# A scan and two matrix layers on one core: six equal pairs of tiles in place of one narrow and five full ones, and three orders moved

## The chip, the cores and the metric

One NeuronCore of a Trainium2 chip runs the whole kernel. Its engines work side by side, each through its own list of instructions: TensorE multiplies matrices, VectorE and ScalarE do elementwise work, GpSimd a few sums, and SyncE starts most transfers between HBM and the on-chip memory SBUF. They meet through semaphores alone. The metric is the time of one execution on the device, in microseconds; smaller is better.

## The reference

A gated scan over 6080 tokens of 256 features is followed by two layers with 2048 hidden features each. The first has a leaky activation, the second ELU.

```python
sig = 1.0 / (1.0 + np.exp(-f_logit))
f = lower_bound + (1.0 - lower_bound) * sig
for t in range(S):                       # S = 6080, D = 256
    h = f[:, t] * h + (1.0 - f[:, t]) * x[:, t]
    y[:, t] = h
h = y @ w_in                             # 256 x 2048
g = np.maximum(0.01 * h, h)
x2 = g @ w_out                           # 2048 x 256
h = x2 @ w_in2
g = np.where(h > 0.0, h, np.exp(np.minimum(h, 0.0)) - 1.0)
out = g @ w_out2
```

## The kernel before

Features lie on the 128 partitions, tokens along the free axis. Two neighbouring tiles of tokens form a pair; there are six pairs (`PAIRS`), and each is visited once in each layer, so twelve visits r = 0 to 11 (`R`). Before, the tiles of pair 0 are 480 tokens wide (`N0`) and all others 512 (`BANK`), the width of one PSUM bank. Between the layers the result goes to HBM (`mid`) and comes back.

Each fp32 operand is held as a high and a low part (`x_hi`, `x_lo`, `w_in_hi` and so on), and each product is three matmuls: high by high, high by low, low by high. Each matmul loads its own 128 x 128 weights.

The first visit works on 16 units (`unit_up`, `unit_down`) with the plain eight block products. All later visits (r = 1 to 11) use Strassen's scheme in the form with seven products per 2 x 2 block: `A11, A12, S1, S2, S4, S3, A22`, of which S1 to S4 are sums of weight blocks and T1 to T4 sums of data blocks (`t_sums`). Such a visit has eight steps (`H`), one for each 256 hidden features, and steps count through, s = 0 to 87; `pair_of(s)` gives the visit r and the step p within it. A step has 7 products of 3 matmuls and four down products (`down11`, `down12`, `down22`, `down21`) of 6, so 45 matmuls; TensorE does the down products of step s - 1 in between the products of step s.

Around them ScalarE copies partial sums out of PSUM (`snap1`, `snap5`, `snap2`), takes the activations and casts g to its high part (`split11`, `split_w` for the two blocks 12 and 22 together, `split21`). VectorE adds the other partial sums (`add11`, `add12`, `add22`), finishes activations and subtracts the high part to get the low one (the functions of the same names, `split11`, `split_w`, `split21`). TensorE's `down12` waits for VectorE's `split_w`, product S2 for ScalarE's `snap1`, product A22 for VectorE's `add22`.

While one visit runs, the next pair is made ready by `extra(s)`: in the first layer ScalarE's `tanh` and VectorE's `forget` (the gate), `scan_input`, `scan`, `t_sums` and the splits, each at a given p. All orders are written out by hand, engine by engine, in `step`, `last_step` and `extra`; each engine takes its list strictly in that order. ScalarE's step 0 also copies two sums of the first visit out (`copy_sums`) and splits a weight block (`split_w_in`).

Of the kernel before, what the change touches and what calls it, by code (L numbers as in the profile page):

```python
# [5 lines left out]
BANK = 512  # L6


def bass_gated_scan__leaky_mlp__elu_mlp(
# [20 lines left out]
    D, S = xT.shape  # L30
# [3 lines left out]
    PAIRS = -(-S // (2 * BANK))  # L34
    N0 = (S - (PAIRS - 1) * 2 * BANK) // 2
    R = 2 * PAIRS
# [7 lines left out]
    DMA = 16  # L44
# [9 lines left out]
    def width(r):  # L54
        return N0 if r % PAIRS == 0 else BANK

    def tokens(r, t):
        q, n = r % PAIRS, width(r)
        start = 0 if q == 0 else 2 * N0 + (q - 1) * 2 * BANK
        return slice(start + t * n, start + (t + 1) * n)  # L60
# [31 lines left out]
    with ctx:  # L92
# [138 lines left out]
        def _(sp):  # L231
# [102 lines left out]
            for k in range(K):  # L334
                sp.wait_ge(y_copied[1][k], R)
            sp.dma_start(out_h[:, :, tokens(R - 1, 1)], result[:, 1, :, :]).then_inc(stored, DMA)
            sp.wait_ge(y_copied[0][0], R)
            sp.dma_start(out_h[:, 0, tokens(R - 1, 0)], result[:, 0, 0, :]).then_inc(stored, DMA)
            sp.wait_ge(y_copied[0][1], R)
            sp.dma_start(out_h[:, 1, tokens(R - 1, 0)], result[:, 0, 1, :]).then_inc(stored, DMA)  # L340
            sp.wait_ge(stored, (2 * R + 1) * DMA)
# [19 lines left out]
        def _(sc):  # L361
# [190 lines left out]
            def copy_last(n):  # L552
                sc.wait_ge(last_sums, 1)
                sc.wait_ge(stored, 2 * DMA * (R - 1))
                nc.scalar.copy(result[:, 0, 0, 0:n], y_ps[0][0][:, 0:n]).then_inc(y_copied[0][0], 1)
# [12 lines left out]
            def extra(s):  # L568
# [12 lines left out]
                if r + 1 < PAIRS:  # L581
                    if p == 0:
                        tanh(r + 1, 0)
                        tanh(r + 1, 1)
# [91 lines left out]
            copy_sums(R - 1, 1, 1)  # L676
            copy_last(BANK)

        @block.vector
        def _(ve):  # L680
# [188 lines left out]
            def extra(s):  # L869
# [12 lines left out]
                if r + 1 < PAIRS:  # L882
                    if p == 0:
                        forget(r + 1, 0)
# [30 lines left out]
            def step(s):  # L915
                before = s - 1
                if before >= LEAKY_STEPS:
                    act_w(before)
                add11(s)
                if before >= 0:  # L920
                    split_w(before)
                if before >= LEAKY_STEPS:
                    act21(before)
# [65 lines left out]
            def last_step(s):  # L989
                act_w(s - 1)  # L990
                add11(s)
                act21(s - 1)
                add12(s)
                split_w(s - 1)
                add22(s)
                split21(s - 1)
# [39 lines left out]
            last_step(STEPS - 1)  # L1036
            copy_last(BANK)

# [197 lines left out]
```

## Time and profile before

| | |
|---|---|
| Time, median of 3 runs | 1024.21 us (1023.88 to 1025.13) |
| Profiled execution: time, span | 1024.29 us, 1022.5 us |
| TensorE (PE) busy | 1013.8 us, 99%, 4374 matmuls, 30 of them to warm up |
| VectorE (DVE) busy | 819.4 us, 80% |
| ScalarE (ACT) busy | 613.1 us, 60% |
| Granted clock of TensorE | 1.00 over the whole span |
| Moved by DMA | 42.41 MB, mean 41 GB/s |

Times are from the span's start. A matmul's row runs from its start to the modelled end of its results, and the next matmul starts well before that end; so the distance from start to start, not the duration, is what a matmul costs. In a row, the letters and the L number name the engine and the line of the kernel, then come the operation, what is written and read, and the shape; a bracket gives the idle time ahead and what ended it.

### The profile page before, as it was taken

Reading aid. Unit: us, or ns where it says so; the run is one execution under the profiler, and the core shown is the slowest. Engines: PE = TensorE matmul, PEld = TensorE weight load, DVE = VectorE, ACT = ScalarE, POOL = GpSimd, SP = SyncE. Lnnn points to the kernel's source line nnn. Section 1 sums busy time; section 2 is a strip of 40 time slices with the busy share of each in tenths; the row PEclk is TensorE's granted clock in tenths of the full one; section 3 lists DMA queues with packets and bytes.
Section 4 is the critical chain, followed back from the end, with each engine's and each line's share of the span. In section 5 each row is a group of like instructions: output and inputs, shape, how many; then the busy total and the mean of one; then the engine's idle time right before and its main releaser. Section 6 shows DMA issues by size and latency. Waiting matters only on the chain.

```text
span 1022.5 us, 12438 instructions
## 1 busy us (share of the span) xinstructions
PE 1013.8 (99%) x4374; PEld 817.9 (80%) x4374; DVE 819.4 (80%) x1066; ACT 613.1 (60%) x949; POOL 47.5 (5%) x69
## 2 busy tenths in 40 slices
PE   9999999999999999999999999999999999999998
PEld 6888788788788888888888888888888888888886
DVE  7674887788787788788889888888888888888775
ACT  6664545545544644556676767676666767666664
POOL 0231200000000000022200000000000000000000
PEclk9999999999999999999999999999999999999999
DMA  6412100200300300103130110020011011001001
GB/s 201 145 31 99 54 1 18 107 1 1 124 0 1 106 19 1 60 11 103 42 114 1 42 39 1 1 82 1 1 42 42 1 42 42 0 1 42 1 1 41
DMA packets 24830, 42.41 MB, mean 41 GB/s; under 512 B 2240, under 2 KB 13504, under 8 KB 24768
## 3 DMA queue, kind: packets, MB, share of 16 engines
q1 hardware_dynamic: 24192, 41.36, 11.8%
q8 instruction: 34, 0.56, 0.2%
q10 hardware_dynamic: 576, 0.26, 0.1%
q14 instruction: 28, 0.23, 0.1%
HBM read 29.16 MB, written 12.45 MB: 41 GB/s over the span
## 4 chain that ended last, share of the span: by engine, by line
PE 96%; DVE 2%; ACT 1%; issue 1%; ACTq 0%; DVEq 0%
PE y_ps L1059 17%; PE y_ps L1061 17%; PE y_ps L1060 17%; PE a_ps L1050 8%; PE a_ps L1052 8%; PE a_ps L1051 8%; PE c_ps L1050 4%; PE c_ps L1052 4%; PE c_ps L1051 4%; PE b_ps L1050 2%; PE b_ps L1052 2%; PE b_ps L1051 2%; PE a_ps L1081 1%; PE a_ps L1082 1%; PE a_ps L1083 1%
## 5 line engine op out<-in xcount | busy, mean ns | idle before, releaser
L1059 PE MATMUL y_ps<-g_hi,w_out_hi 128*128 128x512 f32 (+1 forms) x760 | 299.1, 394 | 1.1 <-DVE g_lo L854 0.9
L1060 PE MATMUL y_ps<-g_lo,w_out_hi 128*128 128x512 f32 (+1 forms) x760 | 298.3, 392 | 0.0
L1061 PE MATMUL y_ps<-g_hi,w_out_lo 128*128 128x512 f32 (+1 forms) x760 | 298.3, 392 | 0.0
L1059 PEld LDWEIGHTS y_ps<-g_hi,w_out_hi 128*128 128x128 f32 x760 | 142.7, 188 | 36.8 <-DVE g_lo L854 3.0
L1061 PEld LDWEIGHTS y_ps<-g_hi,w_out_lo 128*128 128x128 f32 x760 | 142.8, 188 | 32.7
L1060 PEld LDWEIGHTS y_ps<-g_lo,w_out_hi 128*128 128x128 f32 x760 | 142.8, 188 | 32.1
L522 ACT CAST g_hi<-e 128x1024 fp32r<-128x1024 f32 (+1 forms) x87 | 91.1, 1047 | 107.2 <-DVE e L840 106.0
L1050 PE MATMUL a_ps<-x_hi,w_in_hi 128*128 128x512 f32 (+1 forms) x352 | 138.7, 394 | 1.7 <-ACT c L462 1.2
L1051 PE MATMUL a_ps<-x_lo,w_in_hi 128*128 128x512 f32 (+1 forms) x352 | 138.5, 394 | 0.0
L1052 PE MATMUL a_ps<-x_hi,w_in_lo 128*128 128x512 f32 (+1 forms) x352 | 138.5, 394 | 0.0
L792 DVE TENSOR_TENSOR c<-c,b_ps 128x512 f32<-128x512 f32 (+1 forms) x88 | 60.3, 685 | 66.7 <-PE b_ps L1052 56.0
L854 DVE TENSOR_TENSOR g_lo<-e,g_hi 128x1024 fp32r<-128x1024 f32 (+1 forms) x87 | 106.0, 1218 | 5.7 <-ACT g_hi L522 1.0
L467 ACT COPY c<-c_ps 128x512 f32<-128x512 f32 (+1 forms) x88 | 51.5, 585 | 74.3 <-PE c_ps L1052 74.3
L483 ACT ACTIVATE e<-c 128x1024 f32<-128x1024 f32 (+1 forms) x48 | 50.5, 1053 | 75.1 <-DVE c L797 70.6
L850 DVE TENSOR_TENSOR g_lo<-e,g_hi 128x512 fp32r<-128x512 f32 (+1 forms) x87 | 60.9, 700 | 30.6 <-ACT g_hi L511 30.5
L797 DVE TENSOR_TENSOR c<-c,c_ps 128x512 f32<-128x512 f32 (+1 forms) x88 | 60.3, 686 | 30.1 <-PE c_ps L1052 29.5
L1050 PEld LDWEIGHTS a_ps<-x_hi,w_in_hi 128*128 128x128 f32 x352 | 66.1, 188 | 18.0 <-ACT c L462 1.7
L1052 PEld LDWEIGHTS a_ps<-x_hi,w_in_lo 128*128 128x128 f32 x352 | 66.1, 188 | 15.4
L1051 PEld LDWEIGHTS a_ps<-x_lo,w_in_hi 128*128 128x128 f32 x352 | 66.1, 188 | 15.3
L1050 PE MATMUL c_ps<-x_hi,w_in_hi 128*128 128x512 f32 (+1 forms) x176 | 69.4, 394 | 0.0
L1052 PE MATMUL c_ps<-x_hi,w_in_lo 128*128 128x512 f32 (+1 forms) x176 | 69.3, 394 | 0.0
L1051 PE MATMUL c_ps<-x_lo,w_in_hi 128*128 128x512 f32 (+1 forms) x176 | 69.2, 393 | 0.0
(108 smaller groups left out, 1474.5 us busy)
## 6 DMA issues: line engine op xcount, KB each, us to landing
f_in<-f_logitT SPq DMA_DIRECT2D x10, 512.0 KB, 5.0
x_in<-xT SPq DMA_DIRECT2D x10, 512.0 KB, 6.2
mid<-result SPq DMA_DIRECT2D x10, 512.0 KB, 3.5
x_in<-mid SPq DMA_DIRECT2D x5, 1024.0 KB, 5.0
outT<-result SPq DMA_DIRECT2D x9, 512.0 KB, 2.7
w_in_raw<-w_in SPq DMA_DIRECT2D x32, 128.0 KB, 2.6
result<-w_out SPq DMA_DIRECT2D x8, 256.0 KB, 4.6
w_out_raw<-w_out SPq DMA_DIRECT2D x8, 256.0 KB, 2.8
```

Of the source, the lines that this page charges most:

```text
L467: nc.scalar.copy(c[:, 2, cols(s)], c_ps[:, cols(s)]).then_inc(snap5_ready, 1)
L522: nc.scalar.copy(g_of(s)[0][:, 1:3, cols(s)], e[:, 1:3, cols(s)]).then_inc(hi_w_ready, 1)
L792: nc.vector.tensor_tensor(c[:, 0, cols(s)], c[:, 0, cols(s)], b_ps[:, cols(s)], ALU.add).then_inc(c11_ready, 1)
L797: nc.vector.tensor_tensor(c[:, 1, cols(s)], c[:, 1, cols(s)], c_ps[:, cols(s)], ALU.add).then_inc(c12_ready, 1)
L850: nc.vector.tensor_tensor(g_of(s)[1][:, 0, cols(s)], e[:, 0, cols(s)], f32_view(g_of(s)[0][:, 0, cols(s)]), ALU.subtract).then_inc(g11_rea ...
L854: nc.vector.tensor_tensor(g_of(s)[1][:, 1:3, cols(s)], e[:, 1:3, cols(s)], f32_view(g_of(s)[0][:, 1:3, cols(s)]), ALU.subtract).then_inc(g ...
L1050: nc.tensor.matmul(out, w_in_hi[:, p, at], hi, start=start, stop=False, skip_group_check=not start)
L1051: nc.tensor.matmul(out, w_in_hi[:, p, at], lo, start=False, stop=False, skip_group_check=not start)
L1052: return nc.tensor.matmul(out, w_in_lo[:, p, at], hi, start=False, stop=True, skip_group_check=not start)
L1059: nc.tensor.matmul(out, w_out_hi[:, p, at], hi, start=(p == 0 and j == 0), stop=False)
L1060: nc.tensor.matmul(out, w_out_hi[:, p, at], lo, start=False, stop=False)
L1061: last = nc.tensor.matmul(out, w_out_lo[:, p, at], hi, start=False, stop=(p == H - 1 and j == 1))
```

## The change

The widths of the six pairs come from a list: 506 for pairs 0 to 3 and 508 for pairs 4 and 5, which again makes 6080 tokens. The gates of the pair with index 2 (two `tanh` on ScalarE, the first `forget` on VectorE) move from step p = 0 of visit 1 to its step p = 1; for later pairs they stay at p = 0. VectorE takes `split_w` of step 0 ahead of `add11` of step 1, in that one step. In the last step VectorE takes `add22` ahead of `split_w` of the step before.

```diff
-    N0 = (S - (PAIRS - 1) * 2 * BANK) // 2
+    NARROW = S // (2 * PAIRS) // 2 * 2
+    WIDER = (S - 2 * PAIRS * NARROW) // 4
+    WIDTHS = [NARROW + (2 if PAIRS - WIDER <= q else 0) for q in range(PAIRS)]
+    assert 2 * sum(WIDTHS) == S
+    N0 = WIDTHS[0]
...
     def width(r):
-        return N0 if r % PAIRS == 0 else BANK
+        return WIDTHS[r % PAIRS]
...
-        start = 0 if q == 0 else 2 * N0 + (q - 1) * 2 * BANK
+        start = 2 * sum(WIDTHS[:q])
...
                 if r + 1 < PAIRS:
-                    if p == 0:
+                    if p == (1 if r == 1 else 0):
                         tanh(r + 1, 0)
                         tanh(r + 1, 1)
...
                 if r + 1 < PAIRS:
-                    if p == 0:
+                    if p == (1 if r == 1 else 0):
                         forget(r + 1, 0)
                     if p == 1:
                         scan_input(r + 1, 0)
...
                 if before >= LEAKY_STEPS:
                     act_w(before)
-                add11(s)
+                if before != 0:
+                    add11(s)
                 if before >= 0:
                     split_w(before)
+                if before == 0:
+                    add11(s)
...
                 add12(s)
+                add22(s)
                 split_w(s - 1)
-                add22(s)
                 split21(s - 1)
```

The last stores and the last copy out of PSUM take the width of the last pair in place of a whole bank.

On ScalarE, this stands at steps 0 and 1 before, from the second of step 0's two copies out of PSUM on (L565). L373 is the weight split, L427 the two tanh, L522 the cast of `split_w(0)`, L493 the activation of block 21, L462 the copy `snap1(1)`:

```order
L565 COPY result<-y_ps_1 128x480
L373 CAST w_in_hi<-w_in_raw 128x512
L427 ACTIVATE f_in<-f_in 128x1024 x2
L522 CAST g_hi<-e 128x1024
L493 ACTIVATE e<-a_ps 128x512
L462 COPY c<-a_ps 128x512
```

And after the change, where all line numbers are 4 higher (L431 the tanh, L526 the cast of `split_w`, L466 the copy):

```order
L569 COPY result<-y_ps_1 128x506
L377 CAST w_in_hi<-w_in_raw 128x512
L526 CAST g_hi<-e 128x2x506
L497 ACTIVATE e<-a_ps 128x506
L466 COPY c<-a_ps 128x506
L537 CAST g_hi<-e 128x506
L471 COPY c<-c_ps 128x506
L476 COPY c<-a_ps 128x506
L515 CAST g_hi<-e 128x506
L431 ACTIVATE f_in<-f_in 128x1012 x2
L526 CAST g_hi<-e 128x2x506
```

The two tanh have moved behind six operations of step 1, ahead of that step's own large cast.

On VectorE, this stands at steps 0 and 1 before, from the leaky function of step 0 on (L840). L727 is `forget`, L792 `add11(1)`, L854 `split_w(0)`:

```order
L840 SCALAR_TENSOR_TENSOR e<-c 128x1024
L685 TENSOR_TENSOR w_in_lo<-w_in_raw,w_in_hi 128x512
L727 TENSOR_SCALAR f_in<-f_in,f_scale,f_shift 128x1024
L792 TENSOR_TENSOR c<-c,b_ps 128x512
L854 TENSOR_TENSOR g_lo<-e,g_hi 128x1024
L830 SCALAR_TENSOR_TENSOR e<-c 128x512
```

And after (L731 `forget`, L796 `add11(1)`, L858 `split_w(0)`, L741 `scan_input`):

```order
L844 SCALAR_TENSOR_TENSOR e<-c 128x2x506
L689 TENSOR_TENSOR w_in_lo<-w_in_raw,w_in_hi 128x512
L858 TENSOR_TENSOR g_lo<-e,g_hi 128x2x506
L796 TENSOR_TENSOR c<-c,b_ps 128x506
L834 SCALAR_TENSOR_TENSOR e<-c 128x506
L862 TENSOR_TENSOR g_lo<-e,g_hi 128x506
L854 TENSOR_TENSOR g_lo<-e,g_hi 128x506
L801 TENSOR_TENSOR c<-c,c_ps 128x506
L806 TENSOR_TENSOR c<-c,a_ps 128x506
L844 SCALAR_TENSOR_TENSOR e<-c 128x2x506
L731 TENSOR_SCALAR f_in<-f_in,f_scale,f_shift 128x1012
L741 SCALAR_TENSOR_TENSOR x_in<-f_in,x_in 128x1012
```

The split has changed places with the sum, and the first gate now stands at the end of step 1, right ahead of the first `scan_input`.

On VectorE in the last step, this stands before, from the activation of block 21 on (L845). L797 is `add12`, L854 `split_w(s - 1)`, L802 `add22`:

```order
L845 SCALAR_TENSOR_TENSOR e<-a_ps,e 128x512
L797 TENSOR_TENSOR c<-c,c_ps 128x512
L854 TENSOR_TENSOR g_lo<-e,g_hi 128x1024
L802 TENSOR_TENSOR c<-c,a_ps 128x512
L858 TENSOR_TENSOR g_lo<-e,g_hi 128x512
```

And after:

```order
L849 SCALAR_TENSOR_TENSOR e<-a_ps,e 128x508
L801 TENSOR_TENSOR c<-c,c_ps 128x508
L806 TENSOR_TENSOR c<-c,a_ps 128x508
L858 TENSOR_TENSOR g_lo<-e,g_hi 128x2x508
L862 TENSOR_TENSOR g_lo<-e,g_hi 128x508
```

The sum of block 22 now stands ahead of the split of the step before.

## Rows read from the trace of the kernel before

**Rows 1.** The page's busy times by engine, us (share of the span), instructions.
```profile
PE 1013.8 (99%) x4374; PEld 817.9 (80%) x4374; DVE 819.4 (80%) x1066; ACT 613.1 (60%) x949; POOL 47.5 (5%) x69
```

**Rows 2.** The page's chain that ended last, shares of the span.
```profile
PE 96%; DVE 2%; ACT 1%; issue 1%; ACTq 0%; DVEq 0%
```

**Rows 3.** Windows: us, busy (xcount) of PE, PEld (weight loads), DVE, ACT, POOL; clock; DMA.
```profile
13.38:23.40 10.02, 10.02 (x47) 8.62 (x46) 8.00 (x11) 7.01 (x13) 0.00 (x0) 1.00 0.30 92
542.44:591.94 49.50, 49.50 (x226) 42.08 (x225) 42.82 (x60) 34.10 (x54) 0.00 (x0) 1.00 0.07 22
612.62:990.62 378.00, 378.00 (x1621) 304.11 (x1620) 318.56 (x432) 251.92 (x388) 0.00 (x0) 1.00 0.06 20
113.51:176.24 62.73, 62.73 (x271) 50.87 (x270) 52.95 (x65) 31.12 (x48) 3.53 (x4) 1.00 0.02 5
```

**Rows 4.** Timeline of steps 0 and 1: start us, duration us, engine, line, operation.
```profile
101.29 2.02 ACT L427 ACTIVATE f_in<-f_in 128x1024 f32<-128x1024 f32 x2
...
103.20 1.04 ACT L522 CAST g_hi<-e 128x1024 fp32r<-128x1024 f32 x1
...
103.63 0.40 PE L1052 MATMUL c_ps<-x_hi,w_in_lo 128*128 128x512 f32 x1
104.13 0.60 ACT L493 ACTIVATE e<-a_ps 128x512 f32<-128x512 f32 x1
104.62 0.59 ACT L462 COPY c<-a_ps 128x512 f32<-128x512 f32 x1
...
105.25 0.69 DVE L792 TENSOR_TENSOR c<-c,b_ps 128x512 f32<-128x512 f32 x1 [2.04 <-ACT c L462]
105.27 0.50 PE L1050 MATMUL a_ps<-x_hi,w_in_hi 128*128 128x512 f32 x1 [1.24 <-ACT c L462]
...
105.83 0.40 PE L1052 MATMUL a_ps<-x_hi,w_in_lo 128*128 128x512 f32 x1
105.85 1.22 DVE L854 TENSOR_TENSOR g_lo<-e,g_hi 128x1024 fp32r<-128x1024 f32 x1
...
107.13 0.50 PE L1059 MATMUL y_ps<-g_hi,w_out_hi 128*128 128x512 f32 x1 [0.90 <-DVE g_lo L854]
```

**Rows 5.** Groups by line and shape, VectorE: xcount | busy us, mean ns | idle.
```profile
L854 DVE TENSOR_TENSOR g_lo<-e,g_hi 128x1024 fp32r<-128x1024 f32 x79 | 96.7, 1224 | 4.1
...
L854 DVE TENSOR_TENSOR g_lo<-e,g_hi 128x960 fp32r<-128x960 f32 x8 | 9.3, 1158 | 1.6 <-ACT g_hi L522 1.0
```

**Rows 6.** Timeline: the head, and two short stalls of TensorE.
```profile
3.92 0.60 ACT L387 ACTIVATE f_in<-f_in 128x480 f32<-128x480 f32 x1
...
10.46 0.49 PE L1081 MATMUL a_ps<-x_hi,w_in_hi 128*128 128x480 f32 x1 [0.41 <-DVE w_in_lo L690]
...
23.62 0.37 PE L1083 MATMUL c_ps<-x_hi,w_in_lo 128*128 128x480 f32 x1
24.07 0.49 PE L1059 MATMUL y_ps<-g_hi,w_out_hi 128*128 128x480 f32 x1
...
535.90 0.37 PE L1052 MATMUL a_ps<-x_hi,w_in_lo 128*128 128x480 f32 x1
536.39 0.49 PE L1059 MATMUL y_ps<-g_hi,w_out_hi 128*128 128x480 f32 x1
```

**Rows 7.** Timeline of the last step, VectorE and TensorE.
```profile
1005.14 0.69 DVE L797 TENSOR_TENSOR c<-c,c_ps 128x512 f32<-128x512 f32 x1 [1.06 <-PE c_ps L1052]
...
1005.75 1.22 DVE L854 TENSOR_TENSOR g_lo<-e,g_hi 128x1024 fp32r<-128x1024 f32 x1
...
1006.73 0.40 PE L1061 MATMUL y_ps<-g_hi,w_out_lo 128*128 128x512 f32 x1
1006.88 0.68 DVE L802 TENSOR_TENSOR c<-c,a_ps 128x512 f32<-128x512 f32 x1
...
1007.62 0.50 PE L1050 MATMUL a_ps<-x_hi,w_in_hi 128*128 128x512 f32 x1 [0.49 <-DVE c L802]
```

**Rows 8.** DMA issues: KB each, median us from issue to landing.
```profile
f_in<-f_logitT SPq DMA_DIRECT2D x4, 240.0 KB, 4.7
```

More of the change, by code:

```diff
@@ L335, in _ @@
                 sp.wait_ge(y_copied[1][k], R)
-            sp.dma_start(out_h[:, :, tokens(R - 1, 1)], result[:, 1, :, :]).then_inc(stored, DMA)
+            sp.dma_start(out_h[:, :, tokens(R - 1, 1)], result[:, 1, :, 0:width(R - 1)]).then_inc(stored, DMA)
             sp.wait_ge(y_copied[0][0], R)
-            sp.dma_start(out_h[:, 0, tokens(R - 1, 0)], result[:, 0, 0, :]).then_inc(stored, DMA)
+            sp.dma_start(out_h[:, 0, tokens(R - 1, 0)], result[:, 0, 0, 0:width(R - 1)]).then_inc(stored, DMA)
             sp.wait_ge(y_copied[0][1], R)
-            sp.dma_start(out_h[:, 1, tokens(R - 1, 0)], result[:, 0, 1, :]).then_inc(stored, DMA)
+            sp.dma_start(out_h[:, 1, tokens(R - 1, 0)], result[:, 0, 1, 0:width(R - 1)]).then_inc(stored, DMA)
             sp.wait_ge(stored, (2 * R + 1) * DMA)
@@ L676, in _ @@
             copy_sums(R - 1, 1, 1)
-            copy_last(BANK)
+            copy_last(width(R - 1))
         @block.vector
@@ L1036, in _ @@
             last_step(STEPS - 1)
-            copy_last(BANK)
+            copy_last(width(R - 1))
         @block.tensor
```

## The prediction

> **What bounds the kernel now.** I read the page's first lines first: TensorE is busy for 1013.8 us, 99% of the span [rows 1], and the chain that ended last is TensorE's for 96% [rows 2]. So the time is the sum of TensorE's own steps plus the places where it stands still. The page's busy time hides both (a matmul's row overlaps the next one's), so I went on to two other views.
>
> First the windows, for the pace of one weight load and matmul. I count weight loads, one to each matmul. In 542.44 to 591.94, where tiles are 480 wide, 225 take 49.50 us: 220.0 ns each. In 612.62 to 990.62, at 512, 1620 take 378.00 us: 233.33 ns. Between these two, 32 columns cost 13.33 ns, 0.4167 ns a column, which is one column a cycle at 2.4 GHz (the rows grant the clock 1.00); what is left over a matmul is 20.0 ns in both. But there is a second, quicker pattern: 270 in 62.73 us at 512 is 232.33 ns, and 46 in 10.02 us at 480 is 217.8 ns [rows 3]. The kernel changes pattern only behind a stall.
>
> Then the timeline, for matmuls whose start lies further behind the last one's than that pace. In rows 4, 6 and 7 the reader is to look at the start-to-start distance, and at a matmul that takes 0.49 or 0.50 us in place of about 0.39: that is the first one behind a stall, and its extra 0.10 us is lost too.
>
> **The widths.** Count the matmuls by their tile's width. The first pair's first visit has 384 (16 units of 24), and each other visit 8 steps of 45, that is 360. First pair: 744 matmuls get 26 columns more. The next three pairs, visited twice: 2160 matmuls get 6 fewer. The last two: 1440 get 4 fewer. In columns: 19,344 - 12,960 - 5,760 = +624, and at 0.4167 ns that is **+0.26 us**. Number of matmuls and of weight loads stay the same, so the 20 ns left over change nothing.
>
> This assumes that a width between 480 and 512 lies on the line between them; the trace has no other width. From below, the quicker pattern everywhere: left over are 17.8 ns (480) or 19.0 ns (512) in place of 20.0. From above, 506 and 508 cost as much as 512. I take the line, with the two patterns in about today's shares, since both known widths of the slow pattern give the same 20.0.
>
> **The head.** The first matmul starts at 10.46, and ScalarE's first operation on the first tile at 3.92 [rows 6]. The chain between is tanh, affine, multiply and scan on tiles that grow by 26/480 = 5.4%: at most 0.35 us of 6.54. VectorE's operations grow by 66 ns for 64 columns [rows 5], so each of some eight in the chain grows by about 27 ns: from below 0.2. The loads that feed the chain carry 5.4% more too, beside it. I take the upper end, **+0.35 us**. The tail's tiles shrink by 4 columns: nothing.
>
> On DMA the Trainium skill speaks against the new widths ("DMA: Bandwidth & Descriptors", section "How a descriptor splits into AXI transactions"): a piece that doesn't start on a multiple of 256 bytes has its first transaction begin below it, and the bytes ahead still cost. Rows of 506 floats are 2,024 bytes, so most pieces now start off such a multiple. By that page the first loads, 4.7 us from issue to landing today [rows 8], and the last store might each take some tenths longer, and the sum would be an estimated 0.3 us higher; no run here shows it yet. Loads and stores between the two ends have most of a pair's eight steps of 10.5 us, and hide it.
>
> **The moved gates (steps 0 and 1).** TensorE stands before product S2 of step 1: start to start 103.63 to 105.27, 1.64 - 0.23 = 1.41 us, with the restart 1.51 us. It waits for ScalarE's copy of step 1 (L462). ScalarE came to it late: two tanh of the third pair (101.29, 2.02 us together), then the cast of g (103.20), the leaky function (104.13) and the copy (104.62 to 105.21) [rows 4]. With the tanh gone the cast starts at 101.29; from its start to the copy's end it's 2.01 us today, so the copy ends at 103.30. TensorE comes to S2 at 103.63 + 0.23 = 103.86, and to its weight load at 103.63. The stall goes: **-1.51 us**.
>
> The tanh now stand behind the cast of block 11 of step 1 and ahead of step 1's large cast. That cast needs VectorE's leaky function over both blocks, which needs product S3. Without the stall, S2 begins at 103.86, and its three matmuls and 12 more (six of a down product, three of S4, three of S3) at 0.233 end S3 at about 107.5; two adds of about 0.7 and the leaky function of about 1.2 put the cast at 109.4 at the earliest. The tanh are done by about 108. They cost nothing there; 1.4 us cover them. VectorE gets 0.81 us more in step 1 and as much less in step 0.
>
> **Split before sum (step 1, VectorE).** Next TensorE stands at 105.83 to 107.13 before the down product of block 12: 1.30 - 0.23 + 0.10 = 1.17 us. It waits for the low half of g (L854, 1.22 us from 105.85), which stood behind the sum of block 11, which stood behind the same copy [rows 4]. In the new order the low half starts when the cast ends, 101.29 + 1.04 = 102.33, and is ready at 103.6; TensorE needs it at 104.56. **-1.17 us**, with 0.9 us to spare. Behind it now queues the sum of block 11, from 103.6 instead of 105.25 [rows 4]: earlier than today all the same.
>
> **Last step.** TensorE would take product A22 at 1006.73 + 0.23 = 1006.96, and does at 1007.62 [rows 7]: 0.66, with the restart 0.76 us. It waits for the sum of block 22 (L802, 1006.88), which stands behind the low half (L854, 1.22 us). With the two exchanged, the sum runs from 1005.83 (the end of L797; S3 is through 0.70 us behind S4, whose end let L797 start at 1005.14) to 1006.5, in time. But the low half then ends at about 1007.7, and TensorE wants it at 1006.96 + 0.70 = 1007.66: 0.05 late and a restart of 0.10. So -0.76 + 0.15: **-0.60 us**.
>
> **Small stalls.** At 23.62 to 24.07 TensorE loses 0.45 - 0.22 + 0.11 = 0.34 us, and at 535.90 to 536.39 0.27 + 0.11 = 0.38 [rows 6], both in 480-wide stretches and both for a low half that is late. Wider tiles slow TensorE by 10.8 ns a matmul, more than they slow the chain it waits for: ahead of the first stand 47 matmuls (+0.5 us) against a chain of ScalarE and VectorE, partly on weights that keep their size, of which 5.4% are at most 0.5 and some 0.3 likely; ahead of the second 33 (+0.36) against four double-width operations of at most 0.054 each. I take **-0.25** and **-0.15 us**; the bounds are nothing and -0.72.
>
> **Sum.** 0.26 + 0.35 - 1.51 - 1.17 - 0.60 - 0.25 - 0.15 = -3.07 us, against the profiled execution's own 1024.29 us (span 1022.5), which is 0.08 over the median of 1024.21: **1021.2 us**.
>
> **Rivals.**
> *Coarse widths (slower).* If TensorE's pace went by blocks of 16 or 32 columns, 506 and 508 would cost what 512 costs: 2904 matmuls by 6 x 0.4167 and 1440 by 4 x 0.4167 ns are 9.7 us, so 1030.9 us. For it: both widths measured are multiples of 32. Against: nothing in the rows but the exact 1 column a cycle. It decides the sign from 0.7 ns a matmul on (3.07 / 4344), and makes it slower by over 0.2% from 1.2. A step of four columns (506 as 508) would cost 2.4 us: 1023.6.
> *Stalls that come back.* The third pair's gates, its first input and its second gate are all in VectorE's step 1 now (about 2.8 us beside some 6.6 of the step's own work, in 10.5), and ScalarE's tanh sit ahead of a cast. If the chain there is over 1.4 us later than I have it, TensorE waits a step later for what it waits for now, 2.68 us return: 1023.9.
> *The quick pattern spreads.* Today the quick pattern ends at the stall at 24 us and the slow one holds from 592 on. With the stalls gone, the pattern of the head may hold longer. At about 1 ns a matmul over all of them that's up to 4 us, over three quarters 3: 1018.
>
> **How the numbers follow.** Measurement tells about 0.2% (2.05 us) from no change, so faster means below 1022.16. My forecast 0.57 (its own range 1019.8 to 1023.0: today 31 of 88 steps run in the quick pattern, and none would cost 31 x 45 x 1 ns = 1.4 us, plus 0.4 where the small stalls stay; 0.07 of it lies above the line); quick pattern 0.13; stalls back 0.15; four-column step 0.05; coarse widths 0.10. Faster: 0.50 + 0.13 = 0.63. Same: 0.07 + 0.15 + 0.05 = 0.27. Slower: 0.10. The range goes from the quick pattern's 1018.0 to the returned stalls with the small ones unchanged too (1023.9 + 0.40), 1024.3, and leaves the coarse widths outside.
>
> **What would show it.** In the trace after: 360 weight loads of a 506-wide visit in 83.1 us, 230.8 ns each (233.3 would be the coarse rival, under 230 the quick pattern); no matmul in steps 0 to 2 more than 0.26 us behind the last; the tanh of the third pair between two casts at about 106 us and idle time of ScalarE behind them; the first matmul at about 10.8; at the end at most one stall of some 0.15 us, before the down product rather than before A22. I'd be wrong by the pace of odd widths first of all, since 4344 matmuls multiply it.

## The result, and the profile after

The changed kernel takes 1008.57 us (median of four runs, 1008.38 to 1010.25) beside 1024.67 us (1023.88 to 1026.14) of the kernel before on the same chip: a ratio of 0.9843, 95% interval 0.983 to 0.9856. The forecast was 1021.2 us, its range 1018.0 to 1024.3. The sign was right, the size too small by a factor of five. The profiled execution took 1008.66 us, its span is 1005.8 us, that is 16.7 us less than before.

The page's busy times of the changed kernel, and its chain that ended last, answer to [rows 1, 2]:

```profile
PE 998.9 (99%) x4374; PEld 821.2 (82%) x4374; DVE 817.5 (81%) x1066; ACT 615.3 (61%) x949; POOL 48.1 (5%) x69
...
PE 96%; DVE 3%; DMA 1%; ACT 0%; issue 0%; SPq 0%; DVEq 0%
```

TensorE is still what the time is made of, with the same number of matmuls. So either they come closer together or there is less waiting. The windows of the changed kernel (columns as in [rows 3]) decide it: the first lies in visits at 506, the second and third in visits at 508.

```profile
595.51:666.91 71.40, 71.40 (x317) 59.53 (x315) 63.01 (x87) 48.99 (x75) 0.00 (x0) 1.00 0.09 30
360.35:428.35 68.00, 68.00 (x301) 56.31 (x300) 54.83 (x70) 32.95 (x52) 0.00 (x0) 1.00 0.07 24
845.84:914.51 68.67, 68.67 (x301) 56.31 (x300) 59.19 (x82) 45.46 (x70) 0.00 (x0) 1.00 0.00 1
```

71.40 us for 315 weight loads is 226.67 ns a matmul at 506. At 508 it is 226.67 ns in one visit and 228.89 ns in the other. Before, 512 cost 233.33 or 232.33 and 480 cost 220.0 or 217.8 [rows 3]. At the granted clock of 1.00 (2.4 GHz) these are 544 and 549.3 cycles for 506 and 508, 560 and 557.6 for 512, 528 for 480. The forecast had 230.83 ns for 506 and 231.67 for 508.

From the starts of all 4344 matmuls the 16.7 us divide so (each visit's pace is the mean of its distances under 245 ns; what the longer ones have above it is a stall):

| | before | after | difference | forecast |
|---|---|---|---|---|
| first matmul starts at | 10.46 us | 11.47 us | +1.0 | +0.35 |
| matmuls at their visit's pace | 1002.0 us | 986.4 us | -15.6 | +0.26 |
| stalls with their restarts | 5.5 us | 3.3 us | -2.2 | -3.68 |
| from the last matmul's start to the end | 4.55 us | 4.67 us | +0.1 | 0 |

The stalls of steps 0 and 1 are gone, as forecast. In the timeline of the changed kernel (ScalarE, VectorE, then the weight loads of product S2, L1057 to L1059, and of the first matmul of the next down product, L1066):

```profile
104.92 1.06 ACT L526 CAST g_hi<-e 128x1012 fp32r<-128x1012 f32 x1
...
106.35 0.59 ACT L466 COPY c<-a_ps 128x506 f32<-128x506 f32 x1
...
109.21 1.05 ACT L431 ACTIVATE f_in<-f_in 128x1012 f32<-128x1012 f32 x1
...
106.01 1.21 DVE L858 TENSOR_TENSOR g_lo<-e,g_hi 128x1012 fp32r<-128x1012 f32 x1 [0.25 <-ACT g_hi L526]
107.14 0.68 DVE L796 TENSOR_TENSOR c<-c,b_ps 128x506 f32<-128x506 f32 x1
...
107.11 0.19 PEld L1057 LDWEIGHTS a_ps<-x_hi,w_in_hi 128*128 128x128 f32 x1
...
107.56 0.19 PEld L1059 LDWEIGHTS a_ps<-x_hi,w_in_lo 128*128 128x128 f32 x1
107.79 0.19 PEld L1066 LDWEIGHTS y_ps<-g_hi,w_out_hi 128*128 128x128 f32 x1
```

The copy that S2 waits for (L466) ends at 106.94, before S2's weight load at 107.11; the low half (L858) ends at 107.22, before 107.79. Loads follow each other by 0.22 to 0.23 us. The first tanh comes at 109.21, behind the casts of step 1, a step later than in [rows 4], and stops nobody.

In the last step of the changed kernel, VectorE's order is the new one, and the weight loads show what TensorE then waits for:

```profile
988.74 0.68 DVE L801 TENSOR_TENSOR c<-c,c_ps 128x508 f32<-128x508 f32 x1 [1.03 <-PE c_ps L1059]
989.43 0.68 DVE L806 TENSOR_TENSOR c<-c,a_ps 128x508 f32<-128x508 f32 x1
990.03 1.21 DVE L858 TENSOR_TENSOR g_lo<-e,g_hi 128x1016 fp32r<-128x1016 f32 x1
...
995.87 1.22 DVE L858 TENSOR_TENSOR x_lo<-e,x_hi 128x1016 fp32r<-128x1016 f32 x1
...
990.31 0.19 PEld L1057 LDWEIGHTS a_ps<-x_hi,w_in_hi 128*128 128x128 f32 x1
...
991.29 0.19 PEld L1066 LDWEIGHTS y_ps<-g_hi,w_out_hi 128*128 128x128 f32 x1 [0.34 <-DVE g_lo L858]
...
997.14 0.19 PEld L1066 LDWEIGHTS y_ps<-x_hi,w_out_hi 128*128 128x128 f32 x1 [0.52 <-DVE x_lo L858]
```

A22 (990.31) no longer waits, as it did in [rows 7]. The small stall at 991.29 was forecast. The one at 997.14 was not.

### The profile page after: what moved, and what is told of

Its sections match the earlier page's. It is cut to its first block, busy times and chain, and to the rows that moved or that the text cites. A ratio compares the mean times of both kernels' runs of the same rounds, so it can differ in the third digit from the quotient of the medians.

```text
span 1005.8 us, 12438 instructions
## 1 busy us (share of the span) xinstructions
PE 998.9 (99%) x4374; PEld 821.2 (82%) x4374; DVE 817.5 (81%) x1066; ACT 615.3 (61%) x949; POOL 48.1 (5%) x69
## 3 DMA queue, kind: packets, MB, share of 16 engines
q1 hardware_dynamic: 24192, 41.36, 12.1%
## 4 chain that ended last, share of the span: by engine, by line
PE 96%; DVE 3%; DMA 1%; ACT 0%; issue 0%; SPq 0%; DVEq 0%
PE y_ps L1066 17%; PE y_ps L1067 17%; PE y_ps L1068 17%; PE a_ps L1058 8%; PE a_ps L1059 8%; PE a_ps L1057 8%; PE c_ps L1057 4%; PE c_ps L1058 4%; PE c_ps L1059 4%; PE b_ps L1058 2%; PE b_ps L1059 2%; PE b_ps L1057 2%; PE a_ps L1088 1%; PE a_ps L1089 1%; PE a_ps L1090 1%; DMA x_in<-xT 1%
## 5 line engine op out<-in xcount | busy, mean ns | idle before, releaser
L1066 PE MATMUL y_ps<-g_hi,w_out_hi 128*128 128x506 f32 (+1 forms) x760 | 296.4, 390 | 0.3
L1067 PE MATMUL y_ps<-g_lo,w_out_hi 128*128 128x506 f32 (+1 forms) x760 | 296.1, 390 | 0.0
L1068 PE MATMUL y_ps<-g_hi,w_out_lo 128*128 128x506 f32 (+1 forms) x760 | 296.0, 389 | 0.0
L1066 PEld LDWEIGHTS y_ps<-g_hi,w_out_hi 128*128 128x128 f32 x760 | 143.3, 189 | 33.2 <-DVE g_lo L858 2.2
L526 ACT CAST g_hi<-e 128x1012 fp32r<-128x1012 f32 (+1 forms) x87 | 91.0, 1045 | 102.4 <-DVE e L844 101.2
L1058 PE MATMUL a_ps<-x_lo,w_in_hi 128*128 128x506 f32 (+1 forms) x352 | 137.2, 390 | 0.0
L1059 PE MATMUL a_ps<-x_hi,w_in_lo 128*128 128x506 f32 (+1 forms) x352 | 137.1, 390 | 0.0
L1057 PE MATMUL a_ps<-x_hi,w_in_hi 128*128 128x506 f32 (+1 forms) x352 | 136.9, 389 | 0.0
L858 DVE TENSOR_TENSOR g_lo<-e,g_hi 128x1012 fp32r<-128x1012 f32 (+1 forms) x87 | 105.4, 1212 | 6.8 <-ACT g_hi L526 1.8
L796 DVE TENSOR_TENSOR c<-c,b_ps 128x506 f32<-128x506 f32 (+1 forms) x88 | 60.1, 682 | 57.3 <-PE b_ps L1059 48.3
L854 DVE TENSOR_TENSOR g_lo<-e,g_hi 128x506 fp32r<-128x506 f32 (+1 forms) x87 | 60.7, 697 | 28.7 <-ACT g_hi L515 28.7
L801 DVE TENSOR_TENSOR c<-c,c_ps 128x506 f32<-128x506 f32 (+1 forms) x88 | 60.0, 682 | 27.2 <-PE c_ps L1059 27.0
L1057 PEld LDWEIGHTS a_ps<-x_hi,w_in_hi 128*128 128x128 f32 x352 | 66.4, 189 | 13.8 <-ACT c L476 0.2
L1059 PEld LDWEIGHTS a_ps<-x_hi,w_in_lo 128*128 128x128 f32 x352 | 66.4, 189 | 13.5
L1058 PE MATMUL c_ps<-x_lo,w_in_hi 128*128 128x506 f32 (+1 forms) x176 | 68.6, 390 | 0.0
L1057 PE MATMUL c_ps<-x_hi,w_in_hi 128*128 128x506 f32 (+1 forms) x176 | 68.6, 390 | 0.0
L1059 PE MATMUL c_ps<-x_hi,w_in_lo 128*128 128x506 f32 (+1 forms) x176 | 68.5, 389 | 0.0
```

The lines of the kernel that those rows point to most:

```text
L526: nc.scalar.copy(g_of(s)[0][:, 1:3, cols(s)], e[:, 1:3, cols(s)]).then_inc(hi_w_ready, 1)
L796: nc.vector.tensor_tensor(c[:, 0, cols(s)], c[:, 0, cols(s)], b_ps[:, cols(s)], ALU.add).then_inc(c11_ready, 1)
L801: nc.vector.tensor_tensor(c[:, 1, cols(s)], c[:, 1, cols(s)], c_ps[:, cols(s)], ALU.add).then_inc(c12_ready, 1)
L854: nc.vector.tensor_tensor(g_of(s)[1][:, 0, cols(s)], e[:, 0, cols(s)], f32_view(g_of(s)[0][:, 0, cols(s)]), ALU.subtract).then_inc(g11_rea ...
L858: nc.vector.tensor_tensor(g_of(s)[1][:, 1:3, cols(s)], e[:, 1:3, cols(s)], f32_view(g_of(s)[0][:, 1:3, cols(s)]), ALU.subtract).then_inc(g ...
L1057: nc.tensor.matmul(out, w_in_hi[:, p, at], hi, start=start, stop=False, skip_group_check=not start)
```

## The experiments

"Bench" below is a kernel with matmuls alone, without the scan and the layers; cycles are the distance from start to start at 2.4 GHz. Float32r is the four-byte type of the high and low parts, bf16 a two-byte type.

**1. The widths alone** (the new list of widths, all three orders as before).

> The changed kernel with its widths alone; the three orders are as before. Theory 'pace' (the gain comes from what a 506- or 508-wide matmul costs, 226.7 ns from start to start in place of 233.3): about 12.5 of the 16 us gained stay, 1011.5 to 1012.5 us, and the two stalls in step 1 and the one in the last step are back, 2.7 and 0.7 us together. Rival 'orders' (the moved instructions give the gain and the pace follows from there being no stall in step 1): 1021 us or more, and the pace is 230 ns or more.

1012.52 us (1011.03 to 1013.21) beside 1025.43: ratio 0.9878 (0.9862 to 0.9895), 12.9 us less. Visits at 506 run at 544 cycles, at 508 at 549.3. The old stalls are all there; in the weight loads of this kernel they stand before S2 and the down product of step 1, and before A22 of the last step:

```profile
107.99 0.19 PEld L1054 LDWEIGHTS a_ps<-x_hi,w_in_hi 128*128 128x128 f32 x1 [1.79 <-ACT c L466]
...
109.83 0.19 PEld L1063 LDWEIGHTS y_ps<-g_hi,w_out_hi 128*128 128x128 f32 x1 [1.31 <-DVE g_lo L858]
...
994.38 0.19 PEld L1054 LDWEIGHTS a_ps<-x_hi,w_in_hi 128*128 128x128 f32 x1 [0.93 <-DVE c L806]
```

So most of the gain is the widths', by the pace: all matmuls at their pace take 987.8 us here, 14.2 less than before, while the stalls take 0.6 more.

**2. The orders alone** (the three new orders, widths as before).

> The changed kernel with the old widths (480 and five of 512); the three orders are the new ones. Theory 'pace': the stalls of step 1 and most of the last step's are gone, 3.3 us less than before and up to 1.4 more or less by the pattern the matmuls fall into: 1020 to 1022.5 us, at 220.0 and 232.3 to 233.3 ns a matmul. Rival 'orders': 1012 us or less.

1020.69 us (1020.26 to 1021.12): ratio 0.9956 (0.9941 to 0.9971), 4.7 us less. The forecast had 3.3 for the orders. In the traces the stalls take 3.1 us less (2.4 in place of 5.5), and another part is pace: a window in the first visit has 270 loads in 58.80 us, 217.8 ns at 480, where the kernel before had fallen to 220.0 by then:

```profile
30.20:89.00 58.80, 58.80 (x271) 50.62 (x270) 37.35 (x40) 38.45 (x57) 17.48 (x24) 1.00 0.24 80
```

All matmuls at their pace take 1001.0 us here, 1.0 less than before. That is the third rival (the quick pattern spreads), and only about 1 us of it. The two spans differ by 4.0 us; the other 0.7 of the 4.7 lie between the medians and no row shows them.

**3. Other widths: a line or steps?** In place of the formula a list, first

```diff
-    WIDTHS = [NARROW + (2 if PAIRS - WIDER <= q else 0) for q in range(PAIRS)]
+    WIDTHS = [494, 508, 506, 508, 512, 512]
```

> All work is done, with pairs 494, 508, 506, 508, 512 and 512 wide. Theory 'staircase' (a matmul costs its columns plus about 36 cycles at 2.4 GHz, rounded up to a multiple of 16 cycles): 494 costs as much as 506, 544 cycles or 226.7 ns; 512 costs 560 cycles, 233.3 ns. Rival 'line' (columns plus a fixed 36 to 38 cycles for widths that aren't multiples of 32): 494 costs 530 to 532 cycles, 221 to 222 ns.

1015.24 us (one run; before 1025.43). The first pair at 494 costs as much as 506:

```profile
30.15:91.35 61.20, 61.20 (x271) 50.87 (x270) 37.24 (x40) 39.22 (x57) 18.57 (x24) 1.00 0.25 83
```

61.20 us for 270 is 226.67 ns; the line says 225.8 for 494 and 230.8 for 506. The line falls. Next, 490 for the first pair and 510 for the five others:

> The changed kernel with other widths: the first pair's two tiles 490, the other five pairs' 510 (the sum is the same 6080 columns). Staircase (a float32r matmul costs a plateau of cycles): 490 costs 528 cycles, 220.0 ns, as 480 does; 510 costs 544 (226.7 ns) as in the bench, or up to 560 (233.3) as 512 does in the kernel. With 744 matmuls at 220.0 and 3600 at 226.7 the time is the changed kernel's 1008.6 less 744 x 6.67 ns = 5.0 and less 720 x about 1 (the 508 visits that cost 549 now) = 0.7: about 1003; with 510 at 560 it is 1008.6 - 5.0 + 3600 x 6.67 ns = 24.0 less 0.8: about 1027. Line (columns at 0.4167 ns and 20 ns): 490 costs 224.2 ns and 510 costs 232.5 ns, about 1020.

1022.86 us (one run; before 1024.39). Windows of r = 0, 2, 3 and 4:

```profile
20.20:80.72 60.52, 60.52 (x272) 51.04 (x270) 39.45 (x46) 40.66 (x61) 15.41 (x20) 1.00 0.26 85
190.17:252.45 62.28, 62.28 (x271) 50.55 (x270) 51.40 (x64) 28.95 (x46) 0.00 (x0) 1.00 0.01 2
275.04:338.04 63.00, 63.00 (x271) 50.49 (x270) 50.95 (x64) 29.17 (x46) 0.00 (x0) 1.00 0.00 1
360.22:421.42 61.20, 61.20 (x272) 50.68 (x270) 50.93 (x64) 29.90 (x46) 0.00 (x0) 1.00 0.00 1
```

The first holds a stall at 24.2 us; without it 490 runs at 536 cycles, not at 528. The others are one width, 510, at 553.6 (554.7 once the visit has settled), 560 and 544 cycles: a visit takes one pace behind its start and keeps it. Eight of ten visits at 510 took 560. And 500, 504, 502, 510, 512, 512:

> The changed kernel with widths 500, 504, 502, 510, 512, 512. Staircase: 500, 504 and 502 cost the same 226.7 ns in their visits (502 at least 223.3, as in the bench), 510 costs 226.7 (bench) to 233.3 ns, 512 costs 232.4 to 233.3; the time is about 1013 to 1016. Line: 228.3, 230.0, 229.2, 232.5 and 233.3 ns, so 0.8 ns between the first three; about 1021.

1022.37 us (one run). Windows at 500, 504, 502 and 510:

```profile
30.06:91.26 61.20, 61.20 (x271) 50.68 (x270) 37.28 (x40) 39.36 (x57) 18.29 (x23) 1.00 0.24 78
110.13:173.13 63.00, 63.00 (x272) 50.67 (x270) 53.19 (x67) 31.33 (x49) 7.10 (x8) 1.00 0.02 5
195.03:256.24 61.21, 61.21 (x272) 50.71 (x270) 50.48 (x64) 29.69 (x46) 0.00 (x0) 1.00 0.00 1
280.15:343.15 63.00, 63.00 (x271) 50.49 (x270) 50.45 (x63) 30.05 (x47) 0.00 (x0) 1.00 0.00 1
```

500 and 502 cost 226.67 ns, but 504 costs 233.33, more than 506. A staircase that rises with the width falls too. That the whole time lies near the 1021 us expected from the line is chance: 504 and 510 were dearer than the line has them, 500 and 502 cheaper.

**4. Matmuls alone, by width.**

> The matmuls by themselves: 21 groups of 90 matmuls on float32r operands, each with its own weight load, at widths 512, 510 and so on down to 472, then seven groups on bfloat16 at 512, 508, 506, 500, 494, 492 and 480, with a stop between groups. The layers and the scan are left out; the output is a copy of some input columns. Theory 'staircase': steps at 508 to 510 and at 492 to 494 and 476 to 478, flat at 226.7 ns from 494 to 506 and at 220.0 ns from 478 to 490 (groups on an edge may lie in between). Rival 'line': 0.83 ns less for every 2 columns, with no flat part. Where bfloat16 shows no steps, they belong to the four-byte weight loads.

Windows of 60 loads in the groups at 512, 506, 494 and 480 in float32r, then 512 and 480 in bf16:

```profile
20.09:33.69 13.60, 13.60 (x61) 11.26 (x60) 0.00 (x0) 0.00 (x0) 0.00 (x0) 1.00 0.00 1
...
84.11:97.71 13.60, 13.60 (x61) 11.26 (x60) 0.00 (x0) 0.00 (x0) 0.00 (x0) 1.00 0.01 1
...
212.21:225.61 13.40, 13.40 (x62) 11.24 (x60) 0.00 (x0) 0.00 (x0) 0.00 (x0) 1.00 0.00 0
360.09:373.09 13.00, 13.00 (x61) 11.24 (x60) 0.00 (x0) 0.00 (x0) 0.00 (x0) 1.00 0.00 0
...
461.14:474.09 12.95, 12.95 (x61) 5.88 (x60) 0.00 (x0) 0.00 (x0) 0.00 (x0) 1.00 0.01 1
581.01:593.16 12.15, 12.15 (x61) 5.87 (x60) 0.00 (x0) 0.00 (x0) 0.00 (x0) 1.00 0.00 1
```

In float32r, 512 and 506 both cost 226.67 ns. The 21 groups cost 544 cycles at 512, 510, 506, 504, 500 and 498, and 546 at 508; 536 at 502, 496 and 494; 533 at 492; 528 at 490, 486 and 482; 542 at 488 and 525 at 484; 520 at 480; 512 from 478 down. So they don't rise evenly here either: 488 costs more than 490 and 502 less than 500. In bf16 it is a line: 215.8 ns at 512 and 202.5 at 480, columns plus 6 cycles. The Trainium skill ("TensorE: Matmul & The Clock Gate", section "Back-to-back issue gap") gives N / 2.4 + 2.5 ns as the gap of a single matmul, its weight load not counted; bf16 agrees to the tenth (215.8 and 202.5), here with a weight load each. Float32r does not: the formula makes 213.3 at 506 and 215.8 at 512, and both cost 226.67. Whether that lies in the four-byte weights or in the four-byte columns that they are multiplied with no run separates: in bf16 both are two bytes wide.

**5. What makes 512, 510 and 504 dearer in the kernel than in the bench?** First, busy neighbours:

> No scan and no layers: TensorE alone makes groups of 60 float32r matmuls with a weight load each, four groups of each width (512, 510, 508, 506, 502, 496, 494, 492, 480); first with the other engines still, then the same again beside a VectorE that adds 128 x 512 tiles out of PSUM and a ScalarE that copies 128 x 512 tiles. Theory A (the pace belongs to the width alone): both halves show the same cycles, 544 at 512 and at 506. Theory B (the busy engines, or where a group starts, shift a plateau's edge): 512 goes to about 560 beside busy engines as in the kernel, 480 to 528, while 506 stays at 544; or the four groups of one width differ from each other by up to 16 cycles.

1076.29 us (one run). At 512, 27 loads with still neighbours, and with VectorE and ScalarE busy:

```profile
21.50:27.62 6.12, 6.12 (x28) 5.07 (x27) 0.00 (x0) 0.00 (x0) 0.00 (x0) 1.00 0.01 3
523.29:529.41 6.12, 6.12 (x28) 5.07 (x27) 6.12 (x11) 6.12 (x13) 0.00 (x0) 1.00 0.00 0
```

Both 226.67 ns. Only 492 differed between groups (528 or 533 cycles). Theory B falls for busy VectorE and ScalarE. GpSimd and the DMA fall by the windows of experiment 3: with nothing on GpSimd and a DMA share of 0.00, 510 took 560 cycles in one visit and 544 in another. Then counts and waits between matmuls:

> No scan and no layers: TensorE alone, groups of 60 float32r matmuls, two groups for each width (512, 510, 508, 506, 504, 502, 494, 480), in three ways: plain; each third matmul adds one to a semaphore; and each third also has a wait ahead of it on a semaphore that has long been there. If the counts or the waits that stand between a kernel's products make its slower paces, 512, 510 and 504 go from 544 to about 560 cycles in the second or third way and 506 stays at 544. If they don't, all three ways read alike, and what makes 512 cost 560 in the kernel and 544 in the bench stays open.

737.09 us (one run). All three ways read alike, 544 cycles at 512, 510, 506 and 504. Then the kernel's own operands, order and banks:

> No scan and no layers: TensorE alone, groups of 90 float32r matmuls, two groups for each width (512, 510, 508, 506, 504, 502, 480), in three ways: the kernel's own step (two of them: its order of products and down products, hi and lo operands from their own tiles, its eight banks of PSUM); the same banks with the bench's operands (eight weights and two tiles in turn); and the bench as before. If what the matmuls read, or where they write, makes the kernel's paces, the first way shows 512, 510 and 504 near 560 cycles, 506 and 502 at 544 and 480 near 528, and the second way tells reading from writing; the third stays at 544, 544, 546, 544, 544, 536 and 520. If all three read alike, the difference is not in TensorE's own stream, and stays open.

942.33 us (one run). Again alike: 544 at 512, 510, 506 and 504, 536 at 502, 520 at 480 in all three ways. A window of 60 loads at 512 in the kernel's own step:

```profile
30.20:43.80 13.60, 13.60 (x62) 11.27 (x60) 0.00 (x0) 0.00 (x0) 0.00 (x0) 1.00 0.01 1
```

Then small stops:

> No scan and no layers: TensorE alone, 540 float32r matmuls in one group for each width (512, 510, 508, 506, 504, 480), and in each group, after every 45 matmuls, a wait for a short copy by VectorE (16 to 496 columns, longer each time), so that the first of the eleven waits stop TensorE not at all and the last ones by some 0.1 to 0.4 us, as the kernel's own small stalls do. Theory L (a pace locks, and a small stall chooses it): behind some of the stops 512, 510 and 504 run at a slower pace, up to 560 cycles, and keep it to the next stop, while 506 comes back to 544 each time; 480 changes between 520 and 528. Rival: every width returns to its pace of the bench (544, 544, 546, 544, 544, 520) behind each stop; then what makes the kernel's 560 stays open.

785.28 us (one run). The waits hardly stopped TensorE: 0 to 0.03 us, and up to 0.11 us at the matmul behind. Every width came back to its pace. The next run stopped it for longer:

> As the run before, whose waits stopped TensorE by no more than 0.01 to 0.03 us; here VectorE's copy begins two matmuls later, so that TensorE stops 0.1 to 0.7 us at each of the eleven places. Theory L (small stops choose the pace): behind some stops 512, 510 and 504 run at a slower pace, up to 560 cycles, to the next stop, and 506 comes back to 544 each time. Rival: 544 at 512, 510, 506 and 504, 546 at 508 and 520 at 480 behind every stop; then what makes the kernel's 560 stays open.

813.05 us (one run). The stops took 0.2 to 0.45 us beyond the pace, and behind each of the eleven every width came back to its pace of the bench; 30 loads at 512 behind one of them:

```profile
93.90:100.70 6.80, 6.80 (x32) 5.63 (x30) 0.00 (x0) 0.00 (x0) 0.00 (x0) 1.00 0.01 2
```

Theory L falls as far as small stops in the bench go. In the kernel before, too, 560 cycles need no stop: the four visits r = 7 to 10 hold them without one distance over 245 ns. What sets 560 in the kernel stays open; each condition was tried by itself, and neither all together nor the operands' values and places in SBUF were.

**6. Is 504 dear because of its place?** Widths 504, 504, 508, 508, 508, 508:

> The changed kernel with widths 504 in the first two pairs and 508 in the other four. Theory W: 504 costs 560 cycles (233.33 ns), as it did in visits 2 and 8 of the run with 500, 504, 502, 510 and 512: 1464 matmuls by 6.67 ns more than at 506 are 9.8 us, and four pairs at 508 add 1440 by up to 2.2 ns, 3.2 us: 1018 to 1022. Theory L: 504 shows 544 cycles in some of its four visits, as in the bench: 1008.6 to 1016.

1020.40 us (one run). A window at 504 in the first visit, and two at 508 in the third and fourth:

```profile
20.04:90.04 70.00, 70.00 (x301) 56.32 (x300) 44.04 (x50) 43.82 (x65) 17.04 (x20) 1.00 0.24 76
200.18:261.38 61.20, 61.20 (x272) 50.69 (x270) 50.73 (x64) 29.92 (x47) 0.00 (x0) 1.00 0.00 1
280.06:341.86 61.80, 61.80 (x271) 50.68 (x270) 50.77 (x64) 29.94 (x46) 0.00 (x0) 1.00 0.00 1
```

504 costs 233.33 ns in all four visits, here in the first pair too: in this kernel it goes with the width, not with the place. The width alone isn't enough, since the bench has 544 cycles for it. 508 takes 544 or 549.3.

**7. The split's order alone** undone in the changed kernel:

```diff
-                if before != 0:
-                    add11(s)
+                add11(s)
...
-                if before == 0:
-                    add11(s)
```

> The changed kernel with VectorE's sum of block 11 back ahead of the low half of g in step 1. If the new order took away a stall of its own, TensorE stands before the down product of block 12 of step 0 again: the low half (1.22 us) then starts behind the sum, about 106.0 in place of 104, ends at about 107 or later, and TensorE loses 0.5 to 1.2 us there, so 1009.1 to 1009.8 in a profile whose first matmul starts as late as the changed kernel's 11.47 (0.9 less at 10.6). If the moved gates alone took both stalls away, nothing changes there.

1009.91 us (one run; first matmul at 11.44). The stall is back, before the same down product, and VectorE's rows show why:

```profile
106.94 0.68 DVE L796 TENSOR_TENSOR c<-c,b_ps 128x506 f32<-128x506 f32 x1 [1.21 <-ACT c L466]
107.53 1.21 DVE L858 TENSOR_TENSOR g_lo<-e,g_hi 128x1012 fp32r<-128x1012 f32 x1
...
108.79 0.19 PEld L1063 LDWEIGHTS y_ps<-g_hi,w_out_hi 128*128 128x128 f32 x1 [1.07 <-DVE g_lo L858]
```

From start to start 1.04 us: 0.92 lost with the restart. S2 does not wait here, since the gates are still moved. So each of the two orders removes a stall of its own. The span is 2.2 us longer than the changed kernel's, and only 0.8 of that are stalls; 1.4 are pace, since the visits r = 4 and 5, at 508, took 549.3 cycles here.

**8. A version that is faster than both.** With TensorE quicker, its stalls where a pair ends have grown (0.1 us each before, 0.2 to 0.3 now). In the changed kernel three of the four copies out of PSUM stand behind each other on ScalarE while VectorE idles, and the first down product waits for the third:

```profile
185.37 1.54 ACT L569 COPY result<-y_ps 128x506 f32<-128x506 f32 x3
...
187.91 0.68 DVE L796 TENSOR_TENSOR c<-c,b_ps 128x506 f32<-128x506 f32 x1 [2.17 <-ACT c L466]
...
186.98 0.19 PEld L1066 LDWEIGHTS y_ps<-g_hi,w_out_hi 128*128 128x128 f32 x1 [0.35 <-issue]
```

The idle of 0.35 us is put down to nothing ("issue"), yet the load comes 0.07 us behind the end of the third copy (186.91). The edit gives one copy to VectorE, at four pair ends; the changed kernel ran beside it as its measure.

```diff
                     copy_sums(r, 1, 0)
-                    copy_sums(r, 1, 1)
+                    if r >= PAIRS - 1:
+                        copy_sums(r, 1, 1)
...
+                if 0 < r < PAIRS - 1:
+                    nc.vector.tensor_copy(result[:, 1, 1, 0:width(r)], y_ps[1][1][:, 0:width(r)]).then_inc(y_copied[1][1], 1)
```

> The changed kernel once more, to stand beside the next one: about 1008.6. Theory L (a pace locks: a visit keeps the pace it takes behind the stalls at its start, and its width only says which paces are open): all eight visits at 506 run at 544 cycles (226.67 ns) as in every run so far; each of the four visits at 508 runs at 544 or at 549.3 cycles, and not necessarily at the same one as before (visits 5 and 6 at 544.0, 11 and 12 at 549.3 there). Theory W (the width alone sets the pace): every visit repeats what it showed.

1008.85 us (1008.55 to 1009.27), ratio 0.9843 (0.9829 to 0.9856). All four visits at 508 took 549.3 cycles this time, r = 4 and 5 too; all eight at 506 took 544.

> The changed kernel, and at the ends of visits 2 to 5 VectorE copies one more sum out of PSUM (two and two in place of three by ScalarE and one by VectorE). TensorE stands there before the first down product (0.34 to 0.42 us from start to start behind 0.23), because the third of ScalarE's copies ends only then, while VectorE has 2.2 us idle. Expected: these four stalls go, 0.22 + 0.22 + 0.30 + 0.23 = 0.97 us with the restarts, and 0.03 to 0.05 us behind each: about 1.0 us less than the changed kernel beside it, 1007.6. Rival (the 0.2 us behind each stall, where the low half of g is late, grows by what the first stall gave): half of it or nothing, 1008.1 to 1008.6. By theory L the visits behind those places may take another pace, +-1.7 us for each visit at 508.

1007.27 us (1007.14 to 1008.05), ratio 0.983 (0.9816 to 0.9843). The times of the two kernels don't overlap. The stalls at the four pair ends are gone but for 0.04 us; here the first, with both copies of VectorE and the two of ScalarE:

```profile
184.37 0.68 DVE L872 COPY result<-y_ps 128x506 f32<-128x506 f32 x1
184.97 0.68 DVE L874 COPY result<-y_ps 128x506 f32<-128x506 f32 x1
...
184.69 1.05 ACT L569 COPY result<-y_ps 128x506 f32<-128x506 f32 x2
...
185.99 0.19 PEld L1069 LDWEIGHTS y_ps<-g_hi,w_out_hi 128*128 128x128 f32 x1
186.22 0.19 PEld L1070 LDWEIGHTS y_ps<-g_lo,w_out_hi 128*128 128x128 f32 x1
```

All stalls together fell from 3.06 to 2.19 us in the two traces, 0.9 of the expected 1.0. The medians differ by 1.6; the first matmul (11.02 against 10.85) is 0.2 of that, and the rest is no more than what runs of one kernel differ by.

## Why the prediction was wrong

**The widths: the step that failed.** "I take the line, with the two patterns in about today's shares, since both known widths of the slow pattern give the same 20.0." Two points always lie on a line; that these had a slope of one column a cycle made it look like a law. The sign of the whole came out right by the stalls alone; the widths' own term was forecast at +0.26 us, and the matmuls' pace measured at -15.6 (-14.2 with the widths alone). A float32r matmul with its weight load doesn't cost its columns. In the kernel (once a visit has settled; number of visits seen in brackets) and in the bench it cost, in cycles:

| width | 480 | 490 | 494 | 500 | 502 | 504 | 506 | 508 | 510 | 512 |
|---|---|---|---|---|---|---|---|---|---|---|
| kernel | 523 or 528 | 536 (2) | 544 (2) | 544 (2) | 544 (2) | 560 (6) | 544 (42) | 549.3 (28), 544 (4) | 560 (10), 554.7 (1), 544 (1) | 557.7 or 560 |
| bench | 520 | 528 | 536 | 544 | 536 | 544 | 544 | 546 | 544 | 544 |

506 costs 14 to 16 cycles less than 512 for 6 columns less. Against the line that's 4.17 ns on 2904 matmuls (12.1 us), 5.0 on 720 and 2.78 on 720 (3.6 and 2.0), together 17.7 us against its +0.26. Of this 1.4 are what the kernel before already had below the line (the quick pattern, 31 of 88 steps), and the first steps behind a stall are a little slower; -15.6 remains. The coarse rival saw steps, and priced them with the wrong sign: I laid the edges of its blocks so that 506 would fall up to 512. The trace had nothing that spoke for either side, and the step multiplied 4344 matmuls, so its bounds should have been the prices of both neighbours, 220.0 and 233.33 ns, and not the quick pattern below and 512 above.

**The moved gates and the split: right.** -1.51 and -1.17 us were forecast, and both stalls are gone, with the order of operations that the forecast walked through; experiment 7 brings back the second alone. The slack before S2's weight load was smaller than forecast (0.17 in place of 0.33 us), because TensorE now comes sooner: 2.19 us behind the start of ScalarE's cast (104.92 to 107.11), forecast 2.34.

**The last step: mis-sized, -0.2 in place of -0.60 us.** The 0.76 us before A22 went. 0.18 came back before the next down product, as forecast (0.15). But 0.36 came back 6 us later, before the last step's own down product of block 12 (997.14). I didn't follow VectorE's list to its end: from the sum of block 12 (L801) to the low half of the last step's g (the second L858) it has work that waits on it and on ScalarE, 8.35 us in the changed kernel (988.74 to 997.09) and 8.24 with the old order in experiment 1 (991.92 to 1000.16). The exchange of two operations on that list doesn't shorten it. In the old order TensorE started that down product at 1000.68, 0.5 us behind the list, so less than 0.5 was to be gained, and a stall there costs a restart.

**The small stalls: wrong.** They were to shrink by 0.25 and 0.15 us, because TensorE would slow by 10.8 ns a matmul there. It slowed by 8.9 ahead of the first and by 6.7 ahead of the second, about as much as the chains ahead grew: the first costs 0.25 us (25.23 to 25.61) in place of 0.34, the second 0.40 (at 528) in place of 0.38. And where tiles were 512, TensorE got quicker: the four pair ends grew by 0.5 us together, which no term had.

**The head: +0.25 to +1.0 us, forecast +0.35.** The first matmul started at 11.47, and in four other runs with 506 in the first pair at 10.71, 10.85, 11.02 and 11.44. The forecast let the loads run beside the chain and gave them no wait of their own. In the changed kernel VectorE's product of gate and input (L709) waits for the second load of x, and the chain that ended last runs through it:

```profile
8.43 0.69 DVE L709 SCALAR_TENSOR_TENSOR x_in<-f_in,x_in 128x506 f32<-128x506 f32 x1 [0.39 <-DMA x_in<-xT]
...
11.47 0.50 PE L1088 MATMUL a_ps<-x_hi,w_in_hi 128*128 128x506 f32 x1 [0.96 <-DVE w_in_lo L694]
```

That load landed 6.24 us behind its issue here and 5.42 to 6.19 in the four others, against 5.34 before, when it was there just in time (at 7.44, its product at 7.53). The rule of the Trainium skill ("DMA: Bandwidth & Descriptors", section "How a descriptor splits into AXI transactions") on pieces that start off a multiple of 256 bytes, from which the forecast had its estimate of 0.3 us, doesn't explain it: this load takes the first tokens of each feature, and features lie 6080 floats apart, 24,320 bytes or 95 times 256, so at every width its pieces start where they did before. The forecast overlooked that, and that the second tile's pieces started off such a multiple before, too (1,920 bytes in). What delays the load is open: it landed after 5.10 us at 494, 5.75 at 500 and 6.12 at 504 (one run each), and by up to 0.8 apart at 506 alone.

## What to carry to other kernels

When a change multiplies a small cost by thousands of matmuls, measure that cost at the very size before anything else: two sizes on a line say nothing of one between them, and a bench of matmuls alone gave the kernel's pace for 500 and 506, but not for the eight other widths (for 510 in one visit of twelve). Where the slowest engine becomes quicker, small stalls in front of it can grow, as four did here, and short operations on idle engines become worth moving. A stall that is taken away by an exchange on another engine's list is only gained as far as that list, followed to its end, is ahead of the engine that waits.

## What the runs showed of the hardware

- A float32r matmul with its own 128 x 128 weights doesn't cost its columns plus a constant: for widths from 472 to 512 most groups and visits took 512, 528, 544 or 560 cycles, 16 apart, and others values between (520, 522.7, 525, 533, 536, 542, 546, 549.3, 554.7, 557.7). Such a value is the mean of a pattern that repeats: at 549.3 the distances are 230, 227 and 230 ns, together 1648 cycles or 103 times 16. In bf16 the same bench costs columns plus 6 cycles.
- The cost doesn't rise evenly with the width: in the kernel 504 costs 560 cycles in six visits of six, 506 costs 544 in 42 of 42.
- One width can have several paces. Once it has settled, a visit keeps one for 70 to 80 us: 510 showed 544, 554.7 and 560 in visits of one run. Busy VectorE and ScalarE, counts, waits, operands, banks and stops of 0.2 to 0.45 us, each by itself, did not do this in the bench. Its cause is open.
